# Attention with swapped gate operands, keys in six padded ranges, queries copied by ScalarE, and seams re-ordered

## What was changed

What it does:

- **Gate products.** The stationary operand is now the gate matrix, padded to 32 columns for each of four blocks, and the moving one is the output row; the four products go to four ranges of 32 partitions of `X_ps`. The result is logits by token columns, so ScalarE copies it to `lgT` (128x128), PE turns it (one 128x128 turn) and VectorE reads it as before. The steps k, q, g (gate product), l (turned logits), x share bank 7; the ranks lie beside the turned logits.
- **Keys.** `kslots` holds six ranges of 160 keys (32 leading and 128 own). A tile's 256 keys are the 96 ahead of its range's start, the 32 leading and the 128 own. ScalarE copies the own keys, and the leading ones once for tiles 1 to 4 and once for tile 5, in place of two copies a tile. For tile 1 of a batch the two extra value loads are issued too, in the new order of rows.
- **Who copies.** ScalarE copies the turned queries; VectorE no longer does. `normalise` moves one half step later, the sum over heads is made once per tile right behind `weigh_logits`, and `pick`, `place_pair` and `low_part` stand in different half steps.
- **Routing.** VectorE waits for the scatters of the batch before directly. GpSimd's list loads the third chunk of weights after batch 0 and the fourth after the first pair of batch 1.
- **Seams.** GpSimd waits for the first expert tile to land before it fetches the next expert's chunks. `load_x2` of the first group is issued four tiles earlier; its gate step and scaling stand inside expert tile 29; the hidden row of tile 30 goes to buffers of its own (`hLh`, `hLl`) and its product to bank 0 (`YL_ps`).

```diff
@@ sync
-                if i >= 2:
+                if i >= 1:
@@ sync, the loop over expert tiles
-            with sp.Fori(0, (MT - 5) // 2) as tp:
+            with sp.Fori(0, FIRST_IN) as tp:
+                pair_of_tiles(tp)
             sp.wait_ge(y_out, 32 * (G + E - 1))
             load_x2(0)
+            with sp.Fori(FIRST_IN, (MT - 5) // 2) as tp:
+                pair_of_tiles(tp)
@@ gpsimd
+                    if (b, i) == (1, 0):
+                        next_part(3)
@@
-            for c in (2, 3):
-                pool.wait_ge(chunk_ready, c - 1)
-                cast_in(c, 0, expert_src(0), XK)
-                fetch(c, expert_src(0)[c], XK[c])
-            with pool.Fori(1, B - 1) as b:
+            next_part(2)
+            for b in range(1, B - 1):
                 batch(b)
             batch(B - 1, last=True)
 
+            pool.wait_ge(xg_in[0], 16)
             for c in range(2):
@@ scalar
-                    act.activation(kwin[:, :, i % 2, 0:GL], klead[:, :, :], ACT.Copy)
-                    act.activation(kwin[:, :, i % 2, GL:P], kwin[:, :, (i - 1) % 2, 2 * P - WIN:2 * P],
-                                   ACT.Copy).then_inc(k_win, 1)
+                own = kslots[:, :, i * KS + GL:(i + 1) * KS]
+                act.activation(own, X_ps[:, :].rearrange("p (j n) -> p j n", j=H // 2), ACT.Copy).then_inc(kt_sb, 1)
+                if i > 1:
+                    return
...
+                act.activation(leads, first, ACT.Copy).then_inc(k_lead, 1)
+
+            def evac_q(b, i):
+                act.wait_ge(qt_ps, b * QT + i + 1)
+                act.activation(qT[:, i % 2, :, :], X_ps[:, :].rearrange("p (j n) -> p j n", j=H // 2),
+                               ACT.Copy).then_inc(qt_sb, 1)
@@ scalar, half step u
                     if row is not None:
                         evac_o(*divmod(row, QT))
+                    if query is not None:
+                        evac_q(*divmod(query, QT))
...
                     if 0 <= u - 1 < NU:
                         exps(u - 1, (0, 1))
-                    if tile_of(u + 2) is not None:
-                        evac_k(*divmod(tile_of(u + 2), QT))
+                    if row is not None and row < LAST:
+                        evac_logits(*divmod(row, QT))
                     if 0 <= u - 1 < NU:
                         exps(u - 1, (2, 3))
                     if 0 <= u - 2 < NU:
                         evac_pt(u - 2)
+                    if key is not None:
+                        evac_k(*divmod(key, QT))
@@ tensor
-                    mm = pe.matmul(X_ps[:, 2 * E * j:2 * E * (j + 1)], oT[:, j, :], wgbd[:, j, :], start=True, stop=True)
-                mm.then_inc(lg_ps, 1)
+                    mm = pe.matmul(X_ps[QD * j:QD * (j + 1), 0:P], wgbd[:, j, :], oT[:, j, :], start=True, stop=True)
+                mm.then_inc(lt_ps, 1)
+
+            def turn_logits(b, i, full=False):
+                pe.wait_ge(lt_sb, b * QT + i + 1)
...
+                pe.transpose(X_ps[:, 0:P], lgT[:, :], ident[:, :]).then_inc(lg_ps, 1)
@@ tensor, the end of the experts
             turn_x2(0, 0, first_ps)
+            turn_end_h(MT - 1)
             moe_down(MT - 2, off_down, e_down)
-            turn_end_h(MT - 1)
             turn_x2(0, 1, first_ps)
-            moe_down(MT - 1, off_last, e_last)
+            moe_down(MT - 1, off_last, e_last, YL_ps, hLh, hLl)
@@ vector, routing
+            def row_free(b, i):
...
+                elif b > 0:
+                    dve.wait_ge(routed[i // 2], 32 * b)
@@ vector, the end of the experts
             gate_shift(0)
+            turn_h(MT - 2, 0); moe_x(MT - 1); turn_h(MT - 2, 1)
             gate_scale(0)
+            moe_ht(MT - 2)
             x2_low(0, 0, first_ps)
+            end_ht(MT - 1, hLh, hLl)
             split_low(0)
             split_low(1)
-            end_ht(MT - 1, hTh, hTl)
             x2_low(0, 1, first_ps)
```

More of the change, by code:

```diff
@@ L72, in build_program @@
         ones = keep("ones", [P, P], BF16)
-        wgbd = keep("wgbd", [P, KB, 2 * E])
+        wgbd = keep("wgbd", [P, KB, QD])
         steps = keep("steps", [P, NT])
@@ L84, in build_program @@
         small = keep("small", [P, 64])
-        lgw = keep("lgw", [P, 2, H, E])
+        lgw = keep("lgw", [P, H, E])
         desc8 = keep("desc8", [P, E])
@@ L123, in build_program @@
         oT = over("oT", [P, KB, P], r=0)
-        klead = over("klead", [P, H // 2, GL], r=0)
+        lgT = over("lgT", [P, P], r=0)
         vraw = over("vraw", [P, QT, DM])
@@ L127, in build_program @@
         kT_at = free[1]
-        kT = over("kT", [P, H // 2, S])
-        kwin, _ = place("kwin", [P, H // 2, 2, 2 * P], F32, kT_at)
+        kslots = over("kslots", [P, H // 2, QT * KS])
+        kT, _ = place("kT", [P, H // 2, S], F32, kT_at)
         bias = over("bias", [P, H, GL + WW])
@@ L189, in build_program @@
         Y_ps = bank[4]
+        YL_ps = bank[0]
+        RANKS = slice(2 * P, 2 * P + 2 * E)
         O2_ps = bank[0:4]
@@ L267, in x_bank_order, with rank_at @@
                 t = tile_of(u - 5)
[L268 to L274, removed]
-            return order
+                if t is not None:
+                    order += [("g", t), ("l", t)] + ([("x", t)] if t < LAST else [])
+            return order
+        def rank_at(u):
+            if u == 2 * (LAST - 1) + 5:
+                return LAST // 2 - 1
+            n = pair_of(u - 9)
+            return n if n is not None and n < LAST // 2 - 1 else None
         XORDER = x_bank_order()
-        XREAD = {"k": kt_sb, "q": qt_sb, "x": x_ready, "l": lg_read, "r": rank_read}
+        XREAD = {"k": kt_sb, "q": qt_sb, "g": lt_sb, "x": x_ready, "l": lg_read, "r": rank_read}
         XORDER_FULL = [("k", i) for i in range(QT)]
         for i in range(QT):
-            XORDER_FULL += [("q", i), ("x", i), ("l", i)] + ([("r", i // 2)] if i % 2 else [])
+            XORDER_FULL += [("q", i), ("g", i), ("x", i), ("l", i)] + ([("r", i // 2)] if i % 2 else [])
         def x_bank_free(eng, kind, b, i, full=False):
@@ L649, in act_steps @@
                 for u in range(-2, NU + 9):
+                    key, query, row = tile_of(u + 2), tile_of(u + 1), tile_of(u - 5)
                     if u == 0:
@@ L654, in act_steps @@
                         mul.then_inc(bias_ready, 1)
-                    if tile_of(u - 5) is not None:
-                        evac_o(*divmod(tile_of(u - 5), QT))
-                    if tile_of(u - 5) == LAST:
+                    if row is not None:
+                        evac_o(*divmod(row, QT))
+                    if query is not None:
+                        evac_q(*divmod(query, QT))
+                    if row == LAST:
+                        evac_logits(*divmod(LAST, QT))
                         normalise_last()
@@ L903, in weigh @@
                     for kk in range(1 if r == 0 else 2):
[L904 removed]
+                        vals = vprev[:, r] if r > 0 and kk == 0 else vraw[:, r]
                         for m in (pair, pair + 2):
@@ L915, in turn_x @@
                     dst = XL_ps
+                    pe.wait_ge(maxed, 4 * (NU - 1))
                 else:
                     x_bank_free(pe, "x", b, i, full)
+                if n is not None:
+                    pe.wait_ge(rank_read, n + 2)
                 for j in range(KB):
@@ L1118, in down @@
                 n = g * PAIRS + p
+                if not again and p == 0:
+                    pe.wait_ge(y_sb, MT + 1)
                 if not again and p % 2 == 0:
@@ L1417, in _ @@
                 dve.wait_ge(tables_in, TI)
-                for i in range(2, QT):
+                for i in range(1, QT):
                     dve.wait_ge(v_in[i], 48)
```

223 lines of the change are left out of this document (129 added, 94 removed).

## The computation

```python
# 1. attention, window of n_local=96 keys back plus the first n_global=8 keys, with a distance bias
scores = scale * q @ k.T + bias;  scores = where(keep, scores, -1e9)
a = exp(scores - max); a = a / (sum(a) + 1e-9);  x = a @ v          # -> (3072, 512)
# 2. routed experts, one of eight per token
logits = x @ w_gate;  expert_idx = argmax(logits)
out[mask] = gate_w[mask] * (relu(x[mask] @ w1[e]) @ w2[e])          # 512 -> 1024 -> 512
# 3. dense layer with a rational activation
h = x @ w_in;  g = (a0 + a1 h + a2 h^2 + a3 h^3) / (1 + |b0||h| + |b1| h^2 + 1e-6)
out = g @ w_out                                                     # 512 -> 2048 -> 512
```

## Baseline

| | |
|---|---|
| median of 3 runs | 1159.46 us (1158.18 to 1160.2) |
| the profiled execution, its time | 1159.18 us |
| its span in the trace | 1157.5 us |
| PE busy | 1100.7 us, 95% of the span |
| VectorE busy | 915.0 us, 79% |
| ScalarE busy | 586.7 us, 51% |
| GpSimd busy | 256.8 us, 22% |

### One profiled run, no edit

The page is one execution under the profiler, slowest core; times in us unless marked ns, Lnnn a source line. Parts: engine busy times, 40 slices in busy tenths (PEclk is TensorE's granted clock), DMA queues, the critical chain, the costliest instruction groups (busy, mean ns, idle before and its releaser), DMA issues.

```text
span 1157.5 us, 19423 instructions
## 1 busy us (share of the span) xinstructions
PE 1100.7 (95%) x5973; PEld 904.6 (78%) x5974; DVE 915.0 (79%) x1830; ACT 586.7 (51%) x1055; POOL 256.8 (22%) x189
## 2 busy tenths in 40 slices
PE   5999899949999999999998999999999999999997
PEld 4777687738888888888876888888888888888886
DVE  6788788747888787878785996987987896986975
ACT  5776677612232323232244665655655655665663
POOL 1111110136556636745600001001000000100101
PEclk9999999959999999999999999999999999999999
DMA  8987662158676858867623002001001001000000
GB/s 198 314 213 191 193 157 56 40 212 265 207 248 227 300 191 285 278 219 276 239 80 128 1 1 72 3 1 60 14 0 46 27 0 46 27 0 1 37 1 37
DMA packets 138137, 141.45 MB, mean 122 GB/s; under 512 B 100448, under 2 KB 100448, under 8 KB 137056
## 3 DMA queue, kind: packets, MB, share of 16 engines
q0 software_dynamic: 27584, 92.48, 22.7%
q1 hardware_dynamic: 110496, 48.26, 15.4%
HBM read 117.65 MB, written 23.32 MB: 122 GB/s over the span
## 4 chain that ended last, share of the span: by engine, by line
PE 80%; DVE 11%; issue 3%; ACT 3%; DMA 2%; POOL 1%; SPq 0%; DVEq 0%; POOLq 0%; ACTq 0%
PE bank L1023 22%; PE bank L1025 22%; PE bank L1024 22%; PE bank L870 3%; PE bank L907 3%; PE bank L883 2%; PE bank L851 2%; PE bank L927 2%; DVE prob L1240 1%; PE bank L1018 1%; DMA routed_x<-xt,slot_now 1%; DVE poly L1587 1%; DVE poly L1585 1%; PE bank L1089 1%; DVE poly L1600 1%
## 5 line engine op out<-in xcount | busy, mean ns | idle before, releaser
L1478 DVE STREAM_TRANSPOSE bank<-hbuf 32x256 f32<-32x256 f32 x464 | 211.5, 456 | 61.9 <-ACT hbuf L695 55.5
L450 POOL TENSOR_TENSOR w_lo<-stage,w_hi 128x2048 fp32r<-128x2048 f32 x32 | 147.6, 4612 | 58.5 <-issue 21.4
L1023 PE MATMUL bank<-x2Th,w_hi 128*128 128x512 f32 x384 | 149.6, 390 | 1.6 <-ACT ybuf L706 1.0
L1023 PE MATMUL bank<-w_hi,gh 128*128 128x512 f32 x384 | 150.5, 392 | 0.3 <-DVE gl L1609 0.3
L1025 PE MATMUL bank<-w_hi,gl 128*128 128x512 f32 x384 | 149.5, 389 | 0.0
L1024 PE MATMUL bank<-w_lo,gh 128*128 128x512 f32 x384 | 149.4, 389 | 0.0
L1024 PE MATMUL bank<-x2Tl,w_hi 128*128 128x512 f32 x384 | 149.4, 389 | 0.0
L1025 PE MATMUL bank<-x2Th,w_lo 128*128 128x512 f32 x384 | 149.4, 389 | 0.0
L580 POOL DMA_INDIRECT out_dram<-stage,ids x24 | 27.4, 1142 | 516.2 <-ACT stage L799 498.2
L1023 PE MATMUL bank<-w_hi,hTh 128*128 x248 | 99.8, 403 | 1.6 <-issue 1.6
L1023 PE MATMUL bank<-w_hi,xTh 128*128 (+1 forms) x248 | 97.7, 394 | 2.2 <-DVE xTl L1466 1.5
(11 more groups left out here) (206 smaller groups left out, 2230.7 us busy)
## 6 DMA issues: line engine op xcount, KB each, us to landing
w_hi<-in_moe_w_dram POOLq DMA_DIRECT2D x32, 1024.0 KB, 6.6
stage<-in_moe_w_dram POOLq DMA_DIRECT2D x32, 1024.0 KB, 8.0
xg<-routed_x SPq DMA_DIRECT2D x31, 256.0 KB, 3.9
routed_y<-ybuf SPq DMA_DIRECT2D x31, 256.0 KB, 2.7
x<-routed_y SPq DMA_DIRECT2D x6, 1056.0 KB, 5.2
kraw<-in_k_dram SPq DMA_DIRECT2D x24, 256.0 KB, 4.2
qraw<-in_q_dram SPq DMA_DIRECT2D x24, 256.0 KB, 4.3
vraw<-in_v_dram SPq DMA_DIRECT2D x24, 256.0 KB, 4.0
```

What stands on the lines that cost most here:

```text
L450: pool.tensor_tensor(w_lo[:, at:at + CH], stage[:, c % 2, :], w_hi[:, at:at + CH].bitcast(F32), ALU.subtract).then_inc(chunk_ready, 1)
L1023: pe.matmul(dst, lhs_hi, rhs_hi, start=first, stop=False)
L1478: ins = dve.transpose(HB_ps[k][r * QD:(r + 1) * QD, :, q % 2 * QD:(q % 2 + 1) * QD], rows)
```

## Forecast, written ahead of the run

PE, busy 95%, was taken as the bound, through its waits and avoidable work, with VectorE next on attention's path. Gains of 7.2 + 5.05 + 2.9 + 4.0 = 19.1 us off 1159.46 gave 1140.4 us; range 1128 to 1149 us.

## On the chip

Run time went down by 1.6%.

| | before | after |
|---|---|---|
| median | 1159.39 us (1158.18 to 1160.2, 4 runs) | **1140.39 us** (1140.3 to 1141.41, 4 runs) |
| span of the profiled execution | 1157.5 us | 1138.7 us |
| ratio after to before | | 0.9839, 95% interval 0.9822 to 0.9856 |

The forecast was 1140.4 us. To see this, compare the same events in both traces. A half step is named by its number (two for each query tile, from 0), and its time is the start of its scores product.

A forecast was written before the change was run, and what follows sets the result against it.

The forecast's parts named there:

- Part 1: PE's gate products: 0.51 us for eight records (or 0.26) plus a 0.11 us turn; PE saves 0.42 us a row.
- Part 2: Attention rows, added up over PE and VectorE: 9.11 us becomes 8.81, 0.30 us a row, 7.2 us in all.
- the walk: The sum of step durations along PE and VectorE for two half steps: 8.88 us before, 8.76 after plus 0.05 rounding.
- times 24 rows: In attention, the 0.30 us gained per row was multiplied by 24 rows, giving 7.2 us.
- Cost nothing, with 0.4 us of cover: ScalarE's added query and gate copies in attention: gate copy done at 2.0 us, needed by PE at 2.44, no loss.
- Part 3: Third batch of attention: the stall behind late scatters, with the slower clock, goes with GpSimd's new order; 5.05 us, other end 0.
- Part 4: Attention to experts: holding two 1 MB fetches shortens the first expert tile's load from 6.8 to 3.9 us; 2.9 us gained.
- Part 5: Experts to last stage: three PE waits totalling 4.5 us go, a new 0.5 us wait comes; 4.0 us gained.
- Rival 1: VectorE isn't the bound in attention; PE's sum decides, 8.29 us a row, 19.7 in place of 7.2: 1127.9; chance 0.18.
- Rival 3: Attention gains nothing because five users of one bank cost 0.3 us a row more in hand-overs: 1147.6 us; chance 0.15.
- Rival 4: Slower: PE waits for ScalarE's gate copy behind two exponentials, 0.97 us a row, 23.3 in all: 1163.7 us; chance 0.07.
- Rival 2: The third batch's stall moves: the fourth weight chunk keeps batch 1's pairs two and three waiting; 1145.4 us, chance 0.10.

The follow-up runs named there:

- gate_values_first: The changed kernel with VectorE reading the gate values and the ranks ahead of its probability copy in the half step of a row: 1134.01 us.
- gate_twice: The changed kernel with the four gate products of a row issued twice, the output being the same: 1142.32 us.

## Looking back

### Why the prediction came out right

**Part 1, the gate products.** I took 0.51 us for eight records and kept 0.26 as the other end. The records last 0.43 us, but on the path they cost 0.36, and eight more 0.21. So what four column ranges side by side cost is nearer to the 0.26, and what the first eight cost beyond that, behind the scores, is some 0.15 us (0.36 - 0.21, an estimate). Together that is less than the 0.51 + 0.10 that I charged. It made no difference to a full row: PE was not the bound there. The Trainium skill (TensorEngine Tiling (Array Packing), Tiling Modes) says that tiles work independently and that a change of mode drains TensorE. The 0.21 us agrees with the first; the 0.15 us agrees in sign with the second, but no run here separates a drain from other costs of a start.

**Part 2, the walk.** The sums came out to 0.03 us: 4.38 + 4.13 = 8.51 us for a pair of half steps, and 0.5 more with the ranks; measured 8.51 (half steps 17 to 19) and 9.04 (18 to 20). The hundredth is luck, since single terms were off and cancelled: the turned probabilities take 1.02 us behind the scores, not 0.87, the queries' turn 0.59 behind the values, not 0.44, and the three changes of 0.10 us are not there; VectorE's copy takes 0.69 us, not 0.60, and its gate operation 0.14 on the path, not 0.23. gate_values_first and gate_twice show that the walk's reason, VectorE ahead of the row's turn, is the true one. Over half steps 5 to 28 and 32 to 47, 38 in all, the gain is 5.69 us or 0.30 us a row, as forecast, but it is a mean of unlike stretches: 0.38 us a row where all rows are full (5 to 12, 17 to 24, 41 to 47) and 0.11 around the first tiles (12 to 17, 36 to 41), where the prediction had said only "shorter before and after alike". What failed is the step "times 24 rows". The rows at the start are not of this pattern: there is no output row yet, the chain runs over ScalarE, and they lost 1.93 us, on the engine that I had costed at nothing. The sentence "Cost nothing, with 0.4 us of cover" looked at the query and gate copies in a full row; what hurts is the key copy, moved behind the probability copy, where PE has nothing else to do. With the rows from half step 5 on (21 of them, 6.3 us) and the start, part 2 comes to 4.4 us instead of 7.2.

**Part 3, the stall.** Half steps 28 to 32 gained 5.44 us, of which two rows' worth is 0.6: 4.8 us, against 5.05. The size was right and the reason was not. I gave all of it to GpSimd's order; with that undone at most 1.6 us come back, and not as VectorE's wait for a scatter. The stall was a race lost by 2.3 us. The faster rows, which release GpSimd 2.26 us sooner, and the division, which stands one half step later, win it without the new order; no run separates these two.

**Part 4, attention to experts.** 5.09 us against 2.9: the load shrinks from 6.77 to 2.85 us (3.92), SP asks for it 0.45 us sooner after the last half step, and the stretch between the first two turns is 0.72 us shorter. The first of these is the mis-sized term: I took the held load at 3.9 us, from a median over loads of 2.6 to 8.3 us. Part of the surplus is this trace, since the kernels that hold the fetches gain 3 to 5.4 us here, and the upper end, 4, was too low all the same.

**Part 5, the last seam.** 4.54 us against 4.0. The new wait of 0.5 us for tile 30's hidden row does not occur: at 584.69 us PE turns that row with no idle time before it. All three waits of rows 8 are gone.

**The rivals.** Rival 1 had the right mechanism for a different kernel: PE's sum decides, at 8.3 to 8.4 us a row, only once VectorE's reads are moved. Rival 3 (attention gains nothing) is refuted, but its reason, one bank with five users, is what the first tile of a batch shows. Rival 4, PE waiting for ScalarE's gate copy, did not happen: no wait of PE from 30 to 225 us is put down to it, in this kernel or in gate_values_first. What does happen is a wait for the query copy, 3 waits of 1.4 us in all in the kernel after and 5 of 3.0 us in gate_values_first. Rival 2 did not happen.

### What to carry to other kernels

Add up a path over both engines, and then ask of every stage whether it has the pattern that was added up: the walk was right for the full rows, too hopeful around the first tile of a batch, and wrong in the first three rows. Before making an engine's work cheaper, move what it waits for: reordering two small reads on VectorE brought 6.4 us, the cheaper product nothing measurable without it and 2.2 us with it. Take the duration of a lone transfer from one that is alone and with its spread, and count behind a PE wait of two microseconds the slower clock that may follow.

### What the runs showed of the hardware that was not expected

Eight records of 128x32 products with 128 moving columns cost 0.36 us on the path, and eight more behind them 0.21 us; sixteen records at 64 columns cost 1.02 us. One wait of 1.87 us was followed by matmuls at the lower of the two clock levels, 0.43 us apart, for 3.3 us, while the wait of 1.88 us at the same place of the kernel before was not. A 256 KB load took 7.7 us beside two 1 MB fetches, and 2.7 to 4.0 us in ten kernels with the fetches held, 2.85 us in the changed one.
